# P*V's left half copied by VectorE and added later, with a full-height last tile and a new order in front and in the second MLP

## The edit

From group 8 on ScalarE copies one half of P*V's bank to `pv_half_sb` while VectorE copies the other to the new `pv_left_sb`; TensorE waits for both copies in place of the sum, and VectorE adds the two copies behind the next step's maximum. The last tile of P*V is taken with 128 rows, whose upper 64 hold zeros, in place of 64. The front's idle products become one instead of two from step 5 on and none in steps 16 and 17; ScalarE's and VectorE's order in steps 16 to 19 changes. In the second MLP, at the first group of each chunk, the down product of two groups before comes ahead of the up product.

```diff
@@ -164,7 +164,7 @@
 
 
 
-        ATT = max(NJ * 384 + 2 * SP_ + 2 * SP_ + 4 * S + 2 * NJ * D + 3 * SP_ + S + 320, 8 * KT * CH2)
+        ATT = max(NJ * 384 + 2 * SP_ + 2 * SP_ + 4 * S + 2 * NJ * D + 3 * SP_ + S + 640, 8 * KT * CH2)
         MLP = 2 * 8 * CH + 2 * KT * CH + KT * CH
         WEIGHTS = 2 * (KT * FF + FT * DM)
         base = (nc.sbuf_base + 31) // 32 * 32
@@ -203,6 +203,7 @@
         e_buf = [cut("att", f"e_buf{n}", SP_, dt=F32) for n in range(3)]
         x_pair = cut("att", "x_pair", S, dt=F32)
         pv_half_sb = cut("att", "pv_half_sb", 320, dt=F32)
+        pv_left_sb = cut("att", "pv_left_sb", 320, dt=F32)
 
         pt2 = place("pt2", [NJ, 256], F32, at["mlp"])
         g_hi = cut("mlp", "g_hi", 8 * CH)
@@ -237,7 +238,7 @@
         names = ("tau_in x_in y_out x2_in zeroed ident_ready ready "
                  "q_scaled q_hi k_hi q_lo k_lo w_hi w_lo_first w_lo w2_lo "
                  "qk_done maxed thr_ready share_ready exped masked eps_ready inverted normed_first normed turned "
-                 "p_hi pv_done pv_half pv_sum "
+                 "p_hi pv_done pv_half pv_left pv_sum "
                  "x_hi_done x_lo_done up_done tanh_done h_read g_hi_done g_lo_done down_done y_read "
                  "x2_hi_done x2_lo_done up2_done copied2 clipped2 exp2 ln2 tanh2 gated2 g2_hi_done g2_lo_done "
                  "down2_done rows_done rows_copied").split()
@@ -483,7 +484,9 @@
             w = group_cols(g)[1]
             pe.wait_ge(s["p_hi"], last + 1)
             pe.wait_ge(v_in[u % 2], 16 * (u // 2 + 1))
-            if g >= 1:
+            if g > H:
+                pe_pv_copied(pe, g - 1)
+            elif g >= 1:
                 pe.wait_ge(s["pv_sum"], g)
             bank, v, moving = pv_bank(g), v_raw[u % 2], pv_moving(g)
 
@@ -493,8 +496,13 @@
                 pe.matmul(bank[sides[j % 2], 0:w], v[:, j, :], moving[:, j, :], start=j < 2, stop=False)
             for side in range(2):
                 c = slice(side * w // 2, (side + 1) * w // 2)
-                mm = pe.matmul(bank[sides[side], c], v[0:D, NJ - 1, :], moving[0:D, NJ - 1, c], start=False, stop=True)
+                mm = pe.matmul(bank[sides[side], c], v[:, NJ - 1, :], moving[:, NJ - 1, c], start=False, stop=True)
             mm.then_inc(s["pv_done"], 1)
+
+        def pe_pv_copied(pe, g):
+
+            pe.wait_ge(s["pv_half"], g + 1)
+            pe.wait_ge(s["pv_left"], g - H + 1)
 
         def act_exp(act, n):
             act.wait_ge(s["maxed"], n + 1)
@@ -542,19 +550,30 @@
             dve.reciprocal(inv_sum[:, c], row_sum_eps[:, c]).then_inc(s["inverted"], 1)
 
         def dve_pv(dve, g):
+
             h = GROUPS[g][1]
             base = (h % 2) * D
             w = group_cols(g)[1]
+            if g < H:
+                dve.wait_ge(s["pv_half"], g + 1)
+                dve.tensor_tensor(x_raw[base:base + D, h // 2, 0:w], pv_bank(g)[0:D, 0:w],
+                                  pv_half_sb[base:base + D, 0:w], ALU.add).then_inc(s["pv_sum"], 1)
+                return
+            dve.wait_ge(s["pv_done"], g + 1)
+            dve.wait_ge(s["pv_sum"], g)
+            dve.tensor_copy(pv_left_sb[base:base + D, 0:w], pv_bank(g)[0:D, 0:w]).then_inc(s["pv_left"], 1)
+
+        def dve_sum(dve, g):
+            h = GROUPS[g][1]
+            rows = slice((h % 2) * D, (h % 2 + 1) * D)
+            w = group_cols(g)[1]
             par, grp = x1_place(g)
             dve.wait_ge(s["pv_half"], g + 1)
-            if g < H:
-                rows = x_raw[base:base + D, h // 2, 0:w]
-            else:
-                rows = x_pair[base:base + D, grp * 256:grp * 256 + w]
+            dve.wait_ge(s["pv_left"], g - H + 1)
             if x1_count(g, (par, grp)):
                 dve.wait_ge(x1_out[par][grp], 16 * x1_count(g, (par, grp)))
-            dve.tensor_tensor(rows, pv_bank(g)[0:D, 0:w], pv_half_sb[base:base + D, 0:w], ALU.add).then_inc(
-                s["pv_sum"], 1)
+            dve.tensor_tensor(x_pair[rows, grp * 256:grp * 256 + w], pv_left_sb[rows, 0:w], pv_half_sb[rows, 0:w],
+                              ALU.add).then_inc(s["pv_sum"], 1)
 
         def pool_row(pool, n):
 
@@ -868,7 +887,8 @@
                     pe_scores(pe, n + 1)
                     if n - 3 in GROUP_AT:
                         pe_pv(pe, GROUP_AT[n - 3])
-                    pe_idle(pe, 6 if n == 0 else 3 if n < 5 else 2)
+                    if n < FRONT:
+                        pe_idle(pe, 6 if n == 0 else 3 if n < 5 else 1)
                     continue
                 halves = HALVES_AT[n]
                 g = GROUP_AT.get(n - 3)
@@ -890,7 +910,7 @@
                 if n + 1 < N:
                     pe_scores(pe, n + 1)
                 if n - 2 < N:
-                    pe.wait_ge(s["pv_sum"], g + 1)
+                    pe_pv_copied(pe, g)
                     pe_turn(pe, n - 2, range(NJ - 1, NJ))
                 for piece, part in halves:
                     pe_half(pe, piece, part)
@@ -901,8 +921,10 @@
                 for part in range(2):
                     pe_half(pe, PIECES[k], part)
             for g in range(1, GROUPS2):
+                if g % NG == 0:
+                    pe_down2(pe, g - 2)
                 pe_up2(pe, g)
-                if g >= 2:
+                if g >= 2 and g % NG != 0:
                     pe_down2(pe, g - 2)
             pe_down2(pe, GROUPS2 - 2)
             pe_down2(pe, GROUPS2 - 1)
@@ -919,18 +941,21 @@
                 for pair in ups_at(n - 1):
                     act_tanh(act, pair)
                 if n < FRONT + 3:
+                    if n == FRONT + 1:
+                        act_p_hi(act, n - 2)
+                    if n == FRONT + 2:
+                        act_pv(act, GROUP_AT[n - 3])
+                        act_x_hi_first(act, X_HI_FIRST[n])
                     if n - 1 >= FRONT:
                         act_norm(act, n - 1)
                     if n >= 0:
                         act_exp(act, n)
-                    if 2 <= n < FRONT + 2:
+                    if 2 <= n != FRONT + 1:
                         act_p_hi(act, n - 2)
-                    if n - 3 in GROUP_AT:
+                    if n < FRONT + 2 and n - 3 in GROUP_AT:
                         act_pv(act, GROUP_AT[n - 3])
-                    if n in X_HI_FIRST:
+                    if n < FRONT + 2 and n in X_HI_FIRST:
                         act_x_hi_first(act, X_HI_FIRST[n])
-                    if n == FRONT + 2:
-                        act_p_hi(act, n - 2)
                     for u in Q_SCALE.get(n, []):
                         act_q_scale(act, u)
                 else:
@@ -998,12 +1023,16 @@
                         dve_y(dve, *PIECES[k][1:])
                 if n >= FRONT + 3 and n - 3 in GROUP_AT:
                     dve_pv(dve, GROUP_AT[n - 3])
+                if n == FRONT + 2:
+                    dve_pv(dve, H - 1)
                 if 0 <= n < N:
                     dve_max(dve, n)
-                for late in (1, 0):
-                    g = GROUP_AT.get(n - 3 - late)
-                    if g is not None and g < H and (g < H - 1) == (late == 1):
-                        dve_pv(dve, g)
+                if n >= FRONT + 3 and n - 3 in GROUP_AT:
+                    dve_sum(dve, GROUP_AT[n - 3])
+                if n == FRONT + 2:
+                    dve_x_lo_first(dve, KT - 1)
+                if n - 4 in GROUP_AT and GROUP_AT[n - 4] < H - 1:
+                    dve_pv(dve, GROUP_AT[n - 4])
                 for u in Q_LO.get(n, []):
                     dve_q_lo(dve, u)
                 for half in range(2):
@@ -1011,9 +1040,8 @@
                         dve_w_lo(dve, W_SLOT[n - 1 - half], half)
                 if n - 1 in X_HI:
                     dve_x_lo(dve, X_HI[n - 1])
-                for late in (1, 0):
-                    if n - late in X_HI_FIRST and (X_HI_FIRST[n - late] < KT - 1) == (late == 1):
-                        dve_x_lo_first(dve, X_HI_FIRST[n - late])
+                if X_HI_FIRST.get(n - 1, KT - 1) < KT - 1:
+                    dve_x_lo_first(dve, X_HI_FIRST[n - 1])
                 for pair in ups_at(n - 2):
                     dve_g_lo(dve, pair)
             for pair in ups_at(N + 2):
```

## The computation

```python
scores = (1 / sqrt(64)) * q @ k.T                 # 4 batches, 8 heads, 576 x 576, head width 64
thresh = max(scores, axis=-1) - tau
scores = where(scores >= thresh, scores, -1e9)
attn = exp(scores - max(scores))
attn = attn / (sum(attn) + 1e-9)
x = attn @ v                                      # P*V; then rearranged to 2304 tokens x 512
h = x @ w_in                                      # first MLP, 512 -> 2048 -> 512
x = (h / (1 + exp(-1.702 * h))) @ w_out
h = x @ w_in2                                     # second MLP, same sizes
out = (h * tanh(log1p(exp(h)))) @ w_out2
```

## Where the time went without the edit

| what | us |
|---|---|
| median of 3 runs | 1137.22 (1136.65 to 1137.47) |
| profiled execution: its own time / its span | 1136.45 / 1134.6 |
| TensorE busy in the span | 1110.3 (98%) |
| VectorE, ScalarE, GpSimd busy | 668.0, 704.4, 261.8 |
| 0 to 50 us: TensorE, VectorE, ScalarE busy | 44.33, 35.39, 30.39 |
| 300 to 600 us: TensorE, VectorE, ScalarE busy | 299.01, 212.90, 218.96 |
| 720 to 1000 us: TensorE, VectorE, ScalarE busy | 278.06, 135.51, 161.25 |

### One profiled run, no edit

How to read it: one execution, slowest core, us unless ns; L and a number is a source line. 1 busy time by engine, 2 the same in 40 slices (tenths; PEclk the granted TensorE clock), 3 DMA queues, 4 the chain that set the end, 5 groups by cost and what they waited for, 6 DMA issues and landing times.

```text
span 1134.6 us, 19730 instructions
## 1 busy us (share of the span) xinstructions
PE 1110.3 (98%) x7770; PEld 996.8 (88%) x7770; DVE 668.0 (59%) x1239; ACT 704.4 (62%) x939; POOL 261.8 (23%) x446
## 2 busy tenths in 40 slices
PE   8889999999999999999999999999999999999998
PEld 6677788898889889898988999998989988998997
DVE  5967777667767766777775334774344345444333
ACT  4788877766767677776775222585564465455453
POOL 4657753333334333343331000000000000000000
PEclk9999999999999999999999999999999999999999
DMA  4644442232233322332320105310000000000000
GB/s 121 188 150 142 128 121 78 66 94 72 73 101 86 88 81 64 90 95 82 89 73 13 41 20 179 128 57 28 29 28 1 29 27 29 29 28 28 1 28 28
DMA packets 61180, 80.45 MB, mean 71 GB/s; under 512 B 6560, under 2 KB 46496, under 8 KB 61088
## 3 DMA queue, kind: packets, MB, share of 16 engines
q1 hardware_dynamic: 61088, 79.19, 23.1%
HBM read 65.54 MB, written 13.63 MB: 70 GB/s over the span
## 4 chain that ended last, share of the span: by engine, by line
PE 84%; DVE 7%; ACT 6%; issue 2%; POOL 1%; DMA 0%; SPq 0%; ACTq 0%; DVEq 0%; POOLq 0%
PE ps_s L714 18%; PE ps_r L599 15%; PE ps_r L619 14%; PE ps_r L737 9%; PE ps_t L477 6%; PE ps_s L459 6%; PE ps_t L493 5%; PE ps_t L737 5%; PE ps_t L619 4%; PE ps_t L496 2%; ACT e_buf L503 2%; DVE e_buf L534 1%; PE ps_t L599 1%; DVE neg_max L527 1%; DVE x_lo L770 1%
## 5 line engine op out<-in xcount | busy, mean ns | idle before, releaser
L534 DVE SCALAR_TENSOR_TENSOR e_buf<-ps_s,neg_thr,e_buf 128x576 f32<-128x576 f32 x144 | 117.6, 817 | 89.1 <-ACT e_buf L503 83.1
L599 PE MATMUL ps_r<-x_hi,wi_lo 128*128 128x256 f32 x544 | 157.8, 290 | 1.6 <-DVE x_lo L672 1.6
L599 PE MATMUL ps_r<-x_lo,wi_hi 128*128 128x256 f32 x544 | 153.6, 282 | 0.0
L599 PE MATMUL ps_r<-x_hi,wi_hi 128*128 128x256 f32 x544 | 153.6, 282 | 0.0
L781 DVE COPY hidden<-ps_s 128x768 f32<-128x768 f32 x48 | 45.9, 957 | 170.5 <-PE ps_s L714 170.5
L810 ACT ACTIVATE m_lo_raw<-m_lo_raw 128x1536 f32<-128x1536 f32 x24 | 35.8, 1492 | 168.8 <-DVE m_lo_raw L788 168.8
L515 ACT COPY pt<-ps_t 128x640 f32<-128x640 f32 x144 | 100.0, 695 | 63.4 <-PE ps_t L477 61.3
L619 PE MATMUL ps_r<-g_hi,wo_lo 128*128 128x256 f32 x464 | 135.5, 292 | 0.0
L565 POOL TENSOR_SCALAR neg_thr<-neg_max,tau_sb 128x1 f32<-128x1 f32 x144 | 69.0, 479 | 271.7 <-DVE neg_max L527 271.7
L714 PE MATMUL ps_s<-x_hi,wi_lo 128*128 128x384 f32 x384 | 129.0, 336 | 2.4 <-DVE x_lo L770 2.4
L619 PE MATMUL ps_r<-g_lo,wo_hi 128*128 128x256 f32 x464 | 130.9, 282 | 0.0
(11 more groups left out here) (103 smaller groups left out, 2695.3 us busy)
## 6 DMA issues: line engine op xcount, KB each, us to landing
k_ll_raw<-in_k SPq DMA_DIRECT2D x64, 288.0 KB, 2.8
v_raw<-in_v SPq DMA_DIRECT2D x64, 160.0 KB, 2.8
wi_lo_raw<-in_moe_w_in SPq DMA_DIRECT2D x16, 512.0 KB, 3.9
wo_lo_raw<-in_moe_w_out SPq DMA_DIRECT2D x16, 512.0 KB, 4.0
q_raw<-in_q SPq DMA_DIRECT2D x32, 192.0 KB, 3.0
x_scratch<-y_acc SPq DMA_DIRECT2D x9, 512.0 KB, 3.4
x_lo_raw<-x_scratch SPq DMA_DIRECT2D x6, 768.0 KB, 4.7
out_rows<-rows_out SPq DMA_DIRECT2D x18, 256.0 KB, 2.1
```

Source lines behind the costliest of these rows:

```text
L534: dve.scalar_tensor_tensor(out=e, in0=scores(n), scalar=neg_thr[:, c], in1=e, op0=ALU.is_le, op1=ALU.mult, accum_out=row_sum[:, c]).then_i ...
L599: mm = pe.matmul(bank[:, part * CH:(part + 1) * CH], wi[w][:, k, f * P:(f + 1) * P], x[:, k, :], start=t == 0, stop=t == 3 * KT - 1)
```

## Measured

Faster: a run takes 1.5% less time than it did.

The kernel after takes 1119.95 us (median of 4 runs, 1119.35 to 1122.19) against 1136.93 us before in the same comparison: 17.0 us less, a ratio of 0.9854 with a 95% interval of 0.9837 to 0.9871. The time lies in the range of the prediction, 5 us above its middle. At a mean granted TensorE clock of 1.00 two executions took 1119.35 and 1119.47 us, the latter the profiled one; the others, at 0.997 and 0.998, took 1122.19 and 1120.42.

The account below looks back on a forecast made before the run. The prediction took TensorE to bound the kernel where most of the change acts. Its terms of 11, 7, 3 and 2 us sum to 23 of 1137; with 22 taken off it said 1115 us, range 1106 to 1128.

Parts of the forecast that it names:

- That TensorE bounds this stretch and VectorE has room: Between 300 and 600 us: TensorE busy 299.01 of 300 us, VectorE 212.90; TensorE cuts count in full, added VectorE work should not.
- The taller last tile: P*V's last tile with 128 rows: the change of tile height goes, one of width stays; 11 us over 56 groups.
- The estimate of 0.2 us: Saving per group from P*V's taller last tile, for 56 groups; the column rate needs 1.44 us, not 1.65.
- The freed bank: Last transpose's wait, 11.6 us in 36 cases: two copies side by side free P*V's bank earlier; some 7 us should go.
- The second MLP: Down product put ahead hides the wait for the input's low part, 4.5 us over 5 chunks, of which 3 us.
- The front: Fewer idle products and P*V copied earlier in three steps: 2 us, since other waits there take the rest back.
- Waits that reappear: Whole kernel: the terms sum to 23 us, but 22 are taken off the time, for waits that reappear.
- The way to the other side: VectorE's copy and later addition delay its maximum, 0.3 us in 56 groups; taller tile saves nothing: 1141 us; slower 0.04.

## Looking back

### Why the prediction was right

It said 1115 us, 22 us less; 17.0 us less were measured, 1119.95 against 1136.93. The main cause is that TensorE, which bounds the kernel, has less to do and to wait for around each P*V: where attention and first MLP share it the trace is 11.5 us shorter. P*V itself accounts for 8.4 us of that (0.15 us in each of 56 groups). The gap ahead of the last transpose, in which TensorE is done with the next step's scores and stands because P*V's bank isn't free, gives 2.2 us (8.38 before, 6.18 after, in total), and MLP products that follow a transpose come 1.9 us closer behind it; about 1 us comes back elsewhere. The second MLP gives 4.1 us and the front 1.4. Each part alone on the kernel before gave 6.2 us (taller tile), 5.6 (two copies), 4.1 (down product ahead) and 1.9 (front), 17.8 in sum. The prediction had 11, 7, 3 and 2 us for them, 23 in sum: two terms too large, one too small, which covers 1.1 us of the others' error.

**That TensorE bounds this stretch and VectorE has room: right.** VectorE did 56 copies more and was busy 690.6 us instead of 668.0; from 300 to 600 us it is busy 228.03 us beside TensorE's 299.42, and the kernel is faster.

```profile
300.00:600.00 300.00, 299.42 (x2479) 277.01 (x2478) 228.03 (x530) 222.43 (x361) 114.21 (x196) 1.00 0.29 83
```

**The taller last tile, sized at 11 us: the mechanism right, the size wrong.** This step was the larger error. With 64 rows the tile's first weight load started 0.37 us behind the last pair of wide passes; with 128 rows it runs beside that pair. That wait of the loads, 25.0 us over 56 groups, is gone, but TensorE gains only 0.15 us per group: 0.10 ahead of the narrow passes (1.23 to 1.13 us for the wide passes of 320 columns) and 0.05 within them (0.42 to 0.37). Most of the load's waiting had lain beside running matmuls. The Trainium skill says on the page "TensorEngine Tiling (Array Packing)", under Key Properties, that a change of the tiling mode drains TensorE; this trace agrees for the change of height, at 0.10 us ahead of the first narrow pass and 0.05 behind it.

The estimate of 0.2 us was what P*V took beyond the columns' rate, 1.65 less 1.44 us, and put all of it down to the height. It said that a change of width stays, but gave it no price. That change is 0.10 us: the transposes start 0.24 us behind the last narrow pair where narrow pairs are 0.13 apart, and 0.36 us behind a wide pass in a kernel where such passes are 0.27 apart. The narrow passes themselves take half the time of wide ones, 0.13 against 0.27 us a pair, as they have half the columns. Of the 8.4 us, 2.0 came back as a longer gap ahead of the last transpose, which leaves the 6.2 us measured with this part alone; beside the two copies it was 6.1.

**The freed bank, sized at 7 us: the mechanism right, the size somewhat high.** The copies gave 5.6 us alone, and the kernel after lost 5.5 without them, so the taller tile takes nothing from them. The 7 us were taken from 11.6 us of waiting of the weight loads, but TensorE's own gap was only 8.38 us in total, and the copies alone cut it by 3.9. A further 2.0 us, at the MLP products behind the transposes, was not in the prediction, and why it comes was not tested. In the whole change the gap falls by 2.2 us only, since a shorter P*V brings TensorE sooner to a bank that is freed no sooner. What is left is engines that come late, as the prediction had said of VectorE: in 9 of the 13 groups that still wait VectorE's copy ended last, mostly behind its gate for the first MLP (the product `h / (1 + exp(-1.702 h))`), and with it go 4.3 of the 6.18 us; in 4 it was ScalarE's, behind other copies as that for the first MLP (`g_hi`), 1.7 us. With both copies put ahead of these two the gap fell to 1.67 us and the time to 1118.12 us.

**The second MLP, sized at 3 us of 4.5: somewhat low.** The part alone gave 4.1 us, nearly all of the loads' wait.

**The front, 2 us: right.** 1.9 us alone. Most of it must be the new order, as the thinner idle products gained next to nothing: with them put back the kernel took 1119.75 us (1119.36 to 1119.98), and without, at full clock, 1119.35 and 1119.47. The order alone was not run.

**Waits that reappear, 1 us taken off: about right between the parts.** Together they gave 0.8 us less than in sum, within the noise of the differences. The waits that did reappear, the 2.0 us behind the taller tile, belong to that part alone.

**The way to the other side (a late maximum, a tile that saves nothing) did not come about.** With the addition put ahead of the maximum, which delays it more, the kernel lost only 1.3 us at full clock.

### What to carry to other kernels

The idle time of weight loads is an upper bound for what a change of tile shape costs, not its price: 25.0 us of it hid 8.4 us of TensorE's time, and the price is the distance between the starts of the passes around the change. Price each change of shape that stays as well. When a buffer holds up the bounding engine, let two engines copy it out at once and do the arithmetic later, and put both copies ahead of whatever else these engines have to do in that step: the order was worth 2.0 us here on top of the 5.6 of the copies, though it cut the gap by 4.5, since work that is pushed back makes waits of its own. Gains from a shorter stretch ahead of a wait are taken back in part at that wait (2.0 of 8.4 us here), and freeing the buffer sooner did not win them back: 1.8 us were still taken back beside the copies.

### What the runs showed of the hardware

**Passes on alternate halves of the columns overlap.** A P*V pass of 64 weight columns and 320 moving columns takes 0.284 us behind one on the same side and 0.141 us when sides alternate, and giving up the alternation cost 60 us, though it took two operations per group off the other engines. The Trainium skill's page "TensorEngine Tiling (Array Packing)", under Key Properties, says that different tiles can load and multiply in parallel; these runs agree.

**Two waits ahead of one transpose.** In the kernel after TensorE waits for ScalarE's copy and then for VectorE's. In all 9 groups in which VectorE's ended last the transpose started 0.15 us behind its end; where ScalarE's did, 0.05 us in all 4. Before, with one wait for VectorE's sum, it was 0.06 us in the 35 groups with a gap. The cause of the 0.09 us was not tested.

**Thinner idle products and the clock.** In the kernels with thinner idle products in the front 12 of 41 executions had a mean granted clock of 0.997 or 0.998 and took 1 to 3 us more; in those that kept them none of 24 did, nor any of the kernel before. The stretch, in the version with both copies first (us from:to, length, then busy time of TensorE, its loads, VectorE, ScalarE, GpSimd; granted clock, DMA share, GB/s):

```profile
50.00:52.00 2.00, 0.80 (x6) 0.83 (x6) 1.90 (x7) 2.00 (x5) 0.95 (x2) 0.86 0.12 42
52.00:54.00 2.00, 2.00 (x10) 1.43 (x10) 1.94 (x3) 1.67 (x3) 1.99 (x3) 0.50 0.03 8
54.00:56.00 2.00, 2.00 (x16) 1.26 (x13) 1.78 (x5) 0.67 (x3) 1.91 (x3) 0.79 0.00 0
```

and in the same version with the idle products as before:

```profile
50.00:52.00 2.00, 0.82 (x7) 0.85 (x8) 1.90 (x7) 2.00 (x5) 0.93 (x3) 1.00 0.31 114
52.00:54.00 2.00, 2.00 (x19) 1.38 (x18) 1.94 (x3) 1.66 (x3) 2.00 (x3) 1.00 0.03 8
```

TensorE stands idle alike between 50 and 52 us in both (in the first it waits 1.45 us for ScalarE's copy of the turned tile), but in the first the clock then falls to 0.50, the lower level of 1.2 GHz, for some us: 10 matmuls start between 52 and 54 us in place of 19. The two kernels with P*V on one side show the same fall, to 0.50 between 52 and 54 us. That the missing idle products are the cause rests on the count of executions and is likely, not shown: the kernels ran on several chips, and of those that kept the idle products only two, with 9 executions, had the new order of the front too. Thinning them gained nothing in the median here, 1119.95 us against 1119.75.
